# From attention to the experts: who zeroes the tail rows, and when the gates are computed

### Which function is being tuned?

```python
def _moe_ref(x, expert_emb, tau, w1, w2):
    xn = x / (np.linalg.norm(x, axis=-1, keepdims=True) + 1e-06)
    en = expert_emb / (np.linalg.norm(expert_emb, axis=-1, keepdims=True) + 1e-06)
    logits = xn @ en.T / tau
    expert_idx = np.argmax(logits, axis=1)
    logits_shift = logits - logits.max(-1, keepdims=True)
    probs = np.exp(logits_shift)
    probs /= probs.sum(-1, keepdims=True) + 1e-09
    gate_w = probs[np.arange(N), expert_idx]
    for e in range(E):
        mask = expert_idx == e
        h = np.maximum(x[mask] @ w1[e], 0.0)
        out[mask] = gate_w[mask, None] * (h @ w2[e])

def reference(**kwargs):
    ...
    attn_out = _attn_ref(**attn_kwargs)
    x = attn_out.transpose(0, 2, 1, 3).reshape(B * S, H * D)
    x = _moe_ref(x=x, **moe_kwargs)
    return _moe2_ref(x=x, **moe2_kwargs)
```

### Which lines change?

The eight zero stores are split between the queues of SyncE and ScalarE. The last batch's squares are computed by ScalarE at the end of the attention block and not at the start of the experts' block. The rows and logits (VectorE) and the square root (ScalarE) come behind slot 0, the exponential and the gates behind slot 1, and the four small copies by SyncE of gates and rows come late, behind the last load. The warm-up ahead of the barrier has 42 matmuls for 26.

```diff
+    def zero_tails(eng, of):
+        eng.wait_ge(s_tail, 1)
+        for e in of:
+            at = eng.value_load(tail_row[0:1, e:e + 1], min_val=0, max_val=E * CAP - P)
+            eng.dma_start(xs_dram[bass.ds(at, P), :].rearrange("p (h d) -> p h d", h=2),
+                          zeros[:, :].unsqueeze(1).to_broadcast([P, 2, DM // 2])).then_inc(s_zero, 16)
...
-            sp.wait_ge(s_tail, 1)
-            for e in range(E):
-                at = sp.value_load(tail_row[0:1, e:e + 1], min_val=0, max_val=E * CAP - P)
-                sp.dma_start(xs_dram[bass.ds(at, P), :].rearrange("p (h d) -> p h d", h=2),
-                             zeros[:, :].unsqueeze(1).to_broadcast([P, 2, DM // 2])).then_inc(s_zero, 16)
+            zero_tails(sp, range(0, E, 2))
             sp.wait_ge(s_zero, 16 * (E + 1))
...
-            warm_up(nc, sc_ps[0][:, 0:BANK], unit(0), 26)
+            warm_up(nc, sc_ps[0][:, 0:BANK], unit(0), 42)
...
             stages(step)
+            for c in range(CH):
+                sum_squares(nc, act, rt, XF, XR, square, B - 1, c)
+            zero_tails(act, range(1, E, 2))
...
-    square = sl("square2", [P, DM], F32)
...
-            sp.wait_ge(s_g, 1)
-            for half_, at in ((0, 0), (1, REM)):
-                sp.dma_start(gate[at:at + REM, TT - 2:TT], grem[0:REM, half_, :]).then_inc(s_gd, 16)
-                sp.dma_start(dest[at:at + REM, TT - 2:TT], drem[0:REM, half_, :]).then_inc(s_gd, 16)
             load(0, 0)
...
             load(SLOTS - 3, 0)
+            sp.wait_ge(s_g, 1)
+            for half_, at in ((0, 0), (1, REM)):
+                sp.dma_start(gate[at:at + REM, TT - 2:TT], grem[0:REM, half_, :]).then_inc(s_gd, 16)
+                sp.dma_start(dest[at:at + REM, TT - 2:TT], drem[0:REM, half_, :]).then_inc(s_gd, 16)
...
         @block.scalar
         def _(act):
-            for c in range(CH):
-                sum_squares(nc, act, rt, XF, XR, square, B - 1, c)
-            act.wait_ge(rt.s_sq, B * CH)
-            nc.scalar.activation(nrm[:, :, :], rt.ss[:, :, :], ACT.Sqrt).then_inc(s_nrm, 1)
-            act.wait_ge(s_lgs, 1)
-            nc.scalar.activation(exs[:, :, :, :], lgn[:, :, :, :], ACT.Exp).then_inc(s_exp, 1)
...
             h_hi(0)
+            act.wait_ge(rt.s_sq, B * CH)
+            nc.scalar.activation(nrm[:, :, :], rt.ss[:, :, :], ACT.Sqrt).then_inc(s_nrm, 1)
...
             slot(1, 1)
+            act.wait_ge(s_lgs, 1)
+            nc.scalar.activation(exs[:, :, :, :], lgn[:, :, :, :], ACT.Exp).then_inc(s_exp, 1)
             slot(2, 0)
...
-            gates()
...
             h_lo(0)
+            rows_and_logits()
...
-            with dve.Fori(1, SLOTS - 1) as s:
+            slot(1)
+            gates()
+            with dve.Fori(2, SLOTS - 1) as s:
                 slot(s)
```

More of the change, by code:

```diff
@@ L1175, in link, with flat, over, rows_and_logits @@
                 dve.wait_ge(s_d, steps[0])
[L1177 to L1184, removed]
+            wide = [P, B * CH, E]
+            def flat(t):
+                return t.rearrange("p b c e -> p (b c) e")
+            def over(t):
+                return t[:, :, :].rearrange("p b c -> p (b c)").unsqueeze(2).to_broadcast(wide)
+            def rows_and_logits():
                 link(nc.vector.tensor_copy(rowf[:, :, :], rt.place[:, :, :]))
@@ L1205, in gates @@
                                         ALU.subtract).then_inc(s_lgs, 1)
+            def gates():
                 dve.wait_ge(s_exp, 1)
```

### Where does the old version spend its time?

One profiled execution on the slowest core, in us unless ns is written; L12 is line 12 of the kernel. 1 busy time (PEld: TensorE's weight loads), 2 busy tenths in 40 slices (PEclk: granted clock), 3 DMA queues, 4 the chain that ended last, 5 costly groups with the idle time before them and its releaser, 6 DMA issues. The chain is left out here.

```text
span 1169.3 us, 18078 instructions
## 1 busy us (share of the span) xinstructions
PE 1087.2 (93%) x5747; PEld 851.8 (73%) x5748; DVE 633.0 (54%) x1222; ACT 557.6 (48%) x997; POOL 521.7 (45%) x496
## 2 busy tenths in 40 slices
PE   4988899889999589999999999799999999999997
PEld 4756667666666378888888887578788788788896
DVE  5876878887887222122122121665555556565654
ACT  4765678677787222122122121644444445444444
POOL 7555566676463252764467544233223222213121
PEclk9998989999999789999999999899999999999999
DMA  3465223234221476787866785100010000000000
GB/s 107 140 210 183 74 75 104 61 104 143 62 69 34 133 283 200 239 289 262 288 237 246 279 295 171 46 10 28 1 45 19 10 36 27 9 36 19 1 37 19
DMA packets 59936, 135.32 MB, mean 116 GB/s; under 512 B 24280, under 2 KB 28120, under 8 KB 57056
## 3 DMA queue, kind: packets, MB, share of 16 engines
q0 software_dynamic: 14496, 84.94, 21.0%
q1 hardware_dynamic: 45376, 49.58, 14.0%
HBM read 76.83 MB, written 19.92 MB: 83 GB/s over the span
## 5 line engine op out<-in xcount | busy, mean ns | idle before, releaser
L1368 POOL TENSOR_TENSOR gl<-rc,gh 128x512 fp32r<-128x512 f32 (+1 forms) x80 | 92.9, 1182 | 300.4 <-ACT gh L1496 300.4
L988 POOL TENSOR_TENSOR ring<-raw,ring 128x1024 f32 (+1 forms) x64 | 151.0, 2391 | 47.4 <-DMA ring<-raw 47.2
L564 DVE TENSOR_REDUCE nmx<-sc_ps 128x1 f32<-128x576 f32 x160 | 120.1, 751 | 51.6 <-PE sc_ps L328 50.5
L452 ACT ACTIVATE ering<-sc_ps,nmx 128x576 f32<-128x576 f32 x160 | 118.0, 738 | 34.1 <-DVE nmx L564 33.8
L327 PE MATMUL sc_ps<-khl,qhh 128*128 128x288 f32 x320 | 109.1, 355 | 24.1 <-POOL khl L775 12.1
L1546 DVE TENSOR_SCALAR rc<-c_h 128x512 f32<-128x512 f32 (+1 forms) x80 | 51.0, 638 | 136.8 <-ACT ea L1483 135.1
L1399 PE MATMUL c_h<-c_xT,ring 128*128 128x512 f32 (+2 forms) x320 | 120.5, 377 | 3.0 <-DVE c_xT L1520 3.0
L377 PE MATMUL o_ps<-pT,v 128*64 128x320 f32 (+1 forms) x640 | 111.2, 462 | 10.3 <-DMA v<-in_v_dram 8.6
L1400 PE MATMUL c_h<-c_xT,ring 128*128 128x512 f32 (+2 forms) x320 | 120.5, 376 | 0.0
L1401 PE MATMUL c_h<-c_xT,ring 128*128 128x512 f32 (+2 forms) x320 | 119.5, 373 | 0.0
L463 ACT ACTIVATE pT<-t_ps 128x512 f32<-128x512 f32 (+1 forms) x160 | 90.2, 564 | 60.8 <-PE t_ps L345 59.0
(11 more groups left out here) (201 smaller groups left out, 2350.3 us busy)
## 6 DMA issues: line engine op xcount, KB each, us to landing
ring<-raw POOLq DMA_DIRECT2D x16, 2048.0 KB, 10.6
raw<-in_moe_w_dram POOLq DMA_DIRECT2D x14, 2048.0 KB, 9.6
q_in<-in_q_dram SPq DMA_DIRECT2D x64, 144.0 KB, 2.7
k_in<-in_k_dram SPq DMA_DIRECT2D x64, 144.0 KB, 2.8
xs<-rows_in SPq DMA_DIRECT2D x25, 256.0 KB, 3.7
slots_out<-ys SPq DMA_DIRECT2D x25, 256.0 KB, 3.9
v<-in_v_dram SPq DMA_DIRECT2D x32, 128.0 KB, 2.6
first<-in_moe_w_dram SPq DMA_DIRECT2D x2, 2048.0 KB, 10.8
```

The lines of the kernel that those rows point to most:

```text
L452: nc.scalar.activation(flat(ering[g % 2]), halves(sc_ps[g % NS]), ACT.Exp, bias=nmx[:, g % 4:g % 4 + 1]).then_inc(s_e, 1)
L564: nc.vector.reduce_max(nmx[:, at:at + 1], halves(sc_ps[g % NS]), AX_XY, negate=True).then_inc(s_max, 1)
L988: ins = nc.gpsimd.tensor_tensor(ring[:, bass.ds(side, 1), 2 * u + 1, w].rearrange("p o w -> p (o w)"), raw[u][:, w], ring[:, bass.ds(side, ...
```

### What were the times without the change?

| what | us |
|---|---|
| median of 3 runs (lowest, highest) | 1171.43 (1169.01, 1173.76) |
| the profiled execution | 1170.88 |
| its span | 1169.3 |
| TensorE busy | 1087.2 (93%) |
| last input of the squares written (GpSimd, L804) | 383.66 to 383.95 |
| tail places ready (VectorE, L698) | 387.15 |
| indirect scatters of the last batch issued (GpSimd, L814) | 387.37 to 393.45 |
| five squares (ScalarE, L868) | 402.38 to 406.37 |
| table loads for square root and exponential (ScalarE) | 1.28 each |
| first rows of the gates' work (VectorE, L1186) to its end (L1212) | 402.34 to 411.00 |

### Did it help?

The kernel needs nearly the same time, 0.47% less.

| | before | after |
|---|---|---|
| median of 9 runs, us (lowest, highest) | 1173.44 (1169.01, 1174.42) | 1166.88 (1164.82, 1170.88) |
| span of the profiled execution, us | 1169.3 | 1165.3 |

The ratio is 0.9953, with a 95% interval of 0.9938 to 0.9969: faster by 5.5 us (3.6 to 7.3). Single runs of either kernel differ by 5 to 6 us, more than most parts of this change are worth, so the parts are read from stretches of the trace between fixed points.

A forecast was written before the change was run, and what follows sets the result against it. DMA throughput was taken to bound the barrier, TensorE the rest. First matmul 5.5 us sooner (including the barrier's 2.5) plus 1 us of clock made 6.5 us, so 1165.0 us, range 1159.5 to 1169.5.

The forecast's parts named there:

- the outcome that had the most chance, over 0.5%: Whole kernel: faster by over 0.5%, chance 0.57; within 0.5% had 0.38, slower 0.05.
- The barrier, forecast 2.5 us sooner: Zero stores ahead of the barrier: DMA engines' throughput limits them, so it opens at 399.8 us, 2.5 us sooner.
- The squares ahead of the barrier cost nothing: Before the barrier: the squares have their inputs before the placing is done and should cost no time there.
- The load takes 3.95 us to the transposes, which I stretch to 4.3: Behind the barrier: load to first transposes grows from 3.95 to 4.3 us, as the weight load runs beside it.
- Two copies in about 1.4 us once they stand first: After the first tile's transposes: the two copies, no longer queued behind the gates, take about 1.4 us together.
- The clock, forecast at 1 us and laid to the longer warm-up: First matmuls behind the barrier: if the clock holds, up to 2 us of half-clock matmuls go; 1 us counted.
- Should hide under the next slot's matmuls: Gates' work behind the first slots: about 3.5 us of VectorE and two table loads should cost TensorE no time.

### Why was the prediction right, and where it missed?

Forecast were 1165.0 us, 6.5 us less than before; measured were 1166.88, by the medians 6.56 us less, by the ratio 5.5. By the ratio the kernel is faster by 0.47%, so the outcome that had the most chance, over 0.5%, was narrowly missed. The main cause is the new order behind the barrier. In the kernel before, ScalarE held the first tile's copy back behind squares, two table loads and the gates' exponential. With them out of the way the first matmul follows its transposes by 2.01 us for 5.40, a gain of 3.39 us. The order also gives the clock's 2.11 us in the first slot: with the order alone changed, that slot's matmuls took 5.73 us for 7.84, too. From the last batch's rank to slot 1's transposes the order alone gave 5.07 us, the two queues alone 2.3, the whole change 7.9; 1.4 us went again in slot 2. Timed alone, the two gave less than these stretches: 2.3 us for the order (0.6 to 4.1 by the interval) and 0.7 us for the queues (at most 2.1). Their profiles show the same, 3.0 and 0.6 us from the rank to the end, because 2.3 and 1.9 us went again behind slot 2, 1.5 us of each by a lower clock in the last slot. The whole change's profile has no such loss (0.1 us). Whether that is chance or belongs to these kernels is open, so the stretches say what each part does where it acts, and not what it is worth alone at the end.

- **The barrier, forecast 2.5 us sooner because the DMA engines and not the issuing limit it: right, 2.1 us.** Two queues cut the issuing from 11.48 to 6.4 us, which would be worth about 5 us, but the stores then ran at a DMA share of 1.02 and the traffic ended 4 us behind the issuing. With half the bytes and as many stores the barrier came 2.5 us sooner still, though the issuing ended only 1.0 us sooner; there the warm-up ahead of the barrier was the last to end. The Trainium skill ("DMA: Bandwidth & Descriptors", § Issuing engines are not separate DMA queues) says that DMAs of all issuing engines run on the same 16 DMA engines, and that issuing from several saves only the issuing time; the trace agrees with the first, by the share of 1.02, and of the 5 us of issuing only 2.1 us were saved at the barrier.
- **The squares ahead of the barrier cost nothing: right as far as the stores go.** ScalarE began them at 386.11 and its first store was issued at 390.69, ahead of SyncE's. One thing stays open: from the last rows (GpSimd) to the rank's last cast it took 3.73 us in four kernels with the squares there and 3.26 and 3.11 in the two without, as TensorE's five matmuls of the rank took 1.21 us for 0.84 and 0.70; a fifth kernel with the squares there took 3.12, so they are not shown to be the reason.
- **"The load takes 3.95 us to the transposes, which I stretch to 4.3": wrong reading, small size.** It took 3.67 in the kernel after. The 3.95 were not the load but the nine warm-ups behind the barrier, 4.07 us at half clock, which stand ahead of the transposes on TensorE. Where they ran at full clock (2.32 us) the transposes came after 2.56 us, although the weights' traffic ran beside the load (this was the kernel with half the bytes of zeros); the last 0.20 us of that was a wait for the load. In the kernel before no wait is recorded ahead of the transposes.
- **Two copies in about 1.4 us once they stand first: right.** From transposes to first matmul 2.01 us measured, 2.0 forecast.
- **The clock, forecast at 1 us and laid to the longer warm-up: a mis-sized term with a wrong cause.** It gave 2.11 us. With the warm-up put back to 26 matmuls slot 0 ran as fast (5.72 us), and the kernel timed the same (1166.28 us). The longer warm-up ended 2.7 us ahead of the barrier's end, and the clock was at half for most of the nine behind it in either case. It rose about when these nine ended, in the kernel before too (0.92 from 406 to 407). There TensorE then idled 4.79 us, the clock was back at half (0.50 from 410 to 416), and most of slot 0 ran so; after the change it idles 1.41 us and the clock holds (1.00 from 407 to 415). That the shorter idle time is what keeps the clock is read from these rows and not shown alone: with only the two queues changed, where TensorE idles 4.27 us, the clock hadn't risen at all (0.50 from 405 to 415), and slot 0's matmuls took 7.23 us.
- **"Should hide under the next slot's matmuls": the step that missed.** The first part of the gates' work and both table loads did hide. The last part did not: VectorE's add fell together with GpSimd's split of expert 1's weights, took 8.78 us for 0.18, and cost 1.44 us on TensorE. With that part one slot later, behind GpSimd's split, the add took 0.18 us and the stretch from slot 2's tile to its hidden rows was back at 18.59 us, from 20.03. The Trainium skill ("SBUF — State Buffer", § Who interferes with whom) lists `tensor_scalar` among the operations that can take the port pair which VectorE shares with GpSimd, where the later one is blocked fully while the other's instruction runs. The trace agrees that it is blocked: the add came 0.70 us into GpSimd's run. But it waited for four instructions, and not for one.

That the sum came out is luck in part, as the misses nearly cancel: 1.1 us more from the clock, 0.6 from the stretch put down to the load and 0.3 in slot 1, against 1.4 in slot 2 and 0.4 at the barrier.

### What carries over to other kernels?

Before a piece of work is moved "under" a busy engine, look at what the other engines do at the place it moves to: a tiny VectorE operation from SBUF to SBUF (here an add of a constant) beside a run of GpSimd tensor operations can take as long as the run, while another (here a sum) beside the same run isn't held up at all. Two queues shortened this series of stores only down to what their bytes needed: add up the bytes and divide by the rate of the fullest window before counting the issuing that is saved. Warm-up matmuls can be worth nothing when idle time follows them (here 16 more with 2.7 us of it), and behind a barrier they can themselves stand in the way of the first real work.

### What did the runs show of the hardware?

- VectorE's add of 128x20 elements waited for all four of GpSimd's subtractions that stood in a row (9.43 us, about 2.4 each), not for the one that was running; it was not let in between them. Its times were 7.82 to 8.90 us in the four kernels where it fell into such a run, each time to within 0.1 us of the run's end, and 0.18 us where GpSimd was idle. The sum just ahead of it, from 128x160 elements in SBUF, took 0.32 us beside the same run.
- An idle time of TensorE of 1.9 us in the last slot was followed by a lower clock (0.66 in a window of 5 us) in two of the profiles, by 0.79 and 0.86 in two such windows in a third, and by the full clock in the four others, which makes 1.5 us of difference between executions of kernels that run the same instructions there.
- Behind a pause of 0.30 us at the barrier the clock stayed at full speed; behind pauses of 2.69 us and more in the other kernels it was at half for most or all of the warm-ups behind the barrier.
